# Rounds that turn two head groups at once, with six whole early products in each

### Which function is being tuned?

```python
# attention: B, H, S, D = 4, 8, 768, 48, a delta rule along S
for t in range(S):
    y[:, :, t] = einsum('bhd,bhde->bhe', q[:, :, t], state)
    v_old = einsum('bhde,bhd->bhe', state, kt)
    state = state + bt * einsum('bhd,bhe->bhde', kt, vt - v_old)      # kt: k normalised
# mixture: N, D, E, F = 3072, 384, 8, 1024; P from exp(logits - max), 8 rounds of row and column sums
logits = x @ w_gate
for e in range(E):
    out += P[:, e:e + 1] * (maximum(x @ w1[e], 0.0) @ w2[e])
# second layer: 384 -> 2048 -> 384
h = x @ w_in
return (h * (1.0 / (1.0 + exp(-1.702 * h)))) @ w_out
```

### What was edited?

A round takes one chunk of two head groups (the two streams are now independent of each other), rather than two chunks of one group, so both halves of a token tile are ready at the end of the round. A tile is transposed in the following round, and the logits of the first six blocks are computed in the rounds too; six tiles and two blocks are left for afterwards. Early groups begin at round 4 rather than 6, stand whole (nine products) at six of the eight places of a round, and number 144, of which 120 are in the rounds: half experts 0 to 3 have blocks 0, 1 and 2 early, the others blocks 0 and 1. The matmuls that only kept TensorE busy in the rounds without early groups become four at each of four places. The first transpose of each inverse goes from TensorE and ScalarE to one instruction of VectorE, the addition of the identity to a chunk's matrix (GpSimd) becomes a subtraction on VectorE, and part of the norms goes from VectorE to GpSimd. After the attention, five early groups stand between the transposes and the logits, three before the exponential, and 16 in the normalisations. All 24 tiles are no longer kept in one array: the last six are, and the transposed ones.

```diff
-BUSY_PRODUCT, BUSY_CORRECT, BUSY_OUTPUT = 10, 10, 4
-EARLY_BLOCKS = 2
-SLOTS = 6
-FIRST_TURN, FIRST_UP = 4, 6
-
-
-def early_slot(p, k):
-
-    if FIRST_TURN <= p <= FIRST_UP and k < 2:
-        return "turn", 2 * (p - FIRST_TURN) + k
-    if p == FIRST_UP:
-        return "up", k - 2
-    if p > FIRST_UP:
-        return "up", (p - FIRST_UP) * SLOTS + k - 2
+EARLY_FROM = 4
+UPS = 6
+BUSY = 4
+
+
+def early_passes(half_experts):
+
+    alone = [(hn, (0,)) for hn in range(4)]
+    both = [(hn, (0, 1)) for hn in range(4, half_experts)]
+    later = [(hn, (1, 2)) for hn in range(4)]
+    return alone + both + later
+
+
+def slots(p):
+
+    items = [None] * 8
+    if EARLY_FROM <= p < 24:
+        for k, at in enumerate((0, 1, 2, 3, 5, 7)):
+            items[at] = ("up", UPS * (p - EARLY_FROM) + k)
+    if 1 <= p <= 18:
+        items[4] = ("turn", p - 1)
+    if p % 3 == 1 and 4 <= p <= 19:
+        items[6] = ("logit", (p - 4) // 3)
+    if p % 3 == 2 and 5 <= p <= 20:
+        items[6] = ("flip", (p - 5) // 3)
+    return items
+
+
+def slot_before(p, at):
+
+    n = 8 * p + at - 2
+    while n >= 0:
+        if (item := slots(n // 8)[n % 8]) is not None:
+            return item
+        n -= 2
     return None
-
-
-def slot_before(p, k):
-
-    at = p * SLOTS + k - 2
-    return early_slot(at // SLOTS, at % SLOTS)
...
-    NPAIR = NCH // 2
-    PAIRS = NG * NPAIR
-    EARLY = E * NH * FC * EARLY_BLOCKS
-    IN_ATTENTION = (PAIRS - FIRST_UP) * SLOTS - 2
-    EARLY_TOK = EARLY_BLOCKS * TB
-    assert EARLY_TOK == S and IN_ATTENTION < EARLY
-    assert DM == KC * P and 2 * GH * D == DM and D <= DP and NPAIR == 3
+    PAIRS = NG // 2 * NCH
+    NSLOT = 3
+    PASSES = early_passes(E * NH)
+    EARLY_OF = [(i, hn, b, f) for i, (hn, blocks) in enumerate(PASSES) for b in blocks for f in range(FC)]
+    PASS_FIRST = [FC * sum(len(blocks) for _, blocks in PASSES[:i]) for i in range(len(PASSES) + 1)]
+    EARLY = len(EARLY_OF)
+    IN_ATTENTION = (PAIRS - EARLY_FROM) * UPS
+    ET = 18
+    EARLY_TOK = ET * P
+    RING = 3
+    assert NT == PAIRS and NT - ET == NCH and IN_ATTENTION < EARLY
...
+        def early_products(pe, n, b, parts):
+
+            i, hn, blk, f = EARLY_OF[n]
+            if 0 in parts:
+                pe.wait_ge(pool_w1e, KC * (i + 1))
+                if n < IN_ATTENTION:
+                    pe.wait_ge(dve_t, TT * (blk + 1))
+            for m in parts:
+                kc, (a, c) = m // len(PARTS), PARTS[m % len(PARTS)]
+                last = pe.matmul(bank[:, b, 0:TB], w1_hl[i % 2][:, a, kc, f * P:(f + 1) * P],
+                                 x_early[:, c, kc, blk * TB:(blk + 1) * TB], start=m == 0,
+                                 stop=m == KC * len(PARTS) - 1)
+            if KC * len(PARTS) - 1 in parts:
+                last.then_inc(pe_e, 1)
...
                     def turn_early(t, b):
 
-                        pe.wait_ge(act_yo, NCH + t + 1)
+                        pe.wait_ge(act_yo, 2 * t + 2)
                         for kc in range(KC):
-                            m = pe.transpose(bank[:, b, kc * P:(kc + 1) * P], x_tok[:, t, kc * P:(kc + 1) * P],
+                            m = pe.transpose(bank[:, b, kc * P:(kc + 1) * P], x_last[:, t % NCH, kc * P:(kc + 1) * P],
                                              ident[:, :])
                         m.then_inc(pe_t, 1)
 
-                    def body(G, i):
-                        ser, dbl, pre = (pair_of(G, i, n) for n in (0, 1, 2))
-
-                        def early(k, part):
-
-                            at = G * NPAIR + i
-                            if (item := early_slot(at, k)) is None:
+                    def logit_products(b, to):
+
+                        pe.wait_ge(dve_t, TT * (b + 1))
+                        pe.wait_ge(dve_gate, 2)
+                        for n, (a, c) in enumerate(PARTS):
+                            for kc in range(KC):
+                                m = pe.matmul(bank[0:E, to, 0:TB], gate_hl[:, a, kc, :],
+                                              x_early[:, c, kc, b * TB:(b + 1) * TB], start=n + kc == 0,
+                                              stop=n == len(PARTS) - 1 and kc == KC - 1)
+                        m.then_inc(pe_lt, 1)
+
+                    def logit_flip(b, to):
+
+                        pe.wait_ge(dve_lt, b + 1)
+                        for t in range(TT):
+                            m = pe.transpose(bank[:, to, t * E:(t + 1) * E], logit_a[0:E, t * P:(t + 1) * P],
+                                             ident[0:E, 0:E])
+                        m.then_inc(pe_logit, 1)
+
+                    def body(p):
+                        ser, dbl, pre = pair(p), pair(p + 1), pair(p + 2)
+
+                        def early(at, parts=range(9)):
+
+                            if (item := slots(p)[at]) is None:
+                                if -1 <= p < EARLY_FROM and at < 4:
+                                    for _ in range(BUSY):
+                                        pe.matmul(bank[:, BE + 1, 3 * P:4 * P], ident16[:, :], ident16[:, :],
+                                                  start=True, stop=True)
                                 return
-                            if part == 0 and (last := slot_before(at, k)) is not None:
-                                if last[0] == "turn":
-                                    pe.wait_ge(dve_t, last[1] + 1)
-                                else:
-                                    pe.wait_ge(act_e, last[1] + 1)
+                            if 0 in parts and (last := slot_before(p, at)) is not None:
+                                done = {"up": act_e, "turn": dve_t, "logit": dve_lt, "flip": act_logit}[last[0]]
+                                pe.wait_ge(done, last[1] + 1)
                             if item[0] == "up":
-                                early_part(pe, item[1], part, BE + k % 2)
-                            elif part == 0:
-                                turn_early(item[1], BE + k % 2)
-
-                        def levels(lev, what):
-                            if dbl is not None:
-                                g, c, p = dbl
-                                what(g, c, 2 * p, p, lev)
-                                what(g, c + 1, 2 * p + 1, p, lev)
-
-                        def prep(a, what, *more):
+                                early_products(pe, item[1], BE + at % 2, parts)
+                            elif item[0] == "turn":
+                                turn_early(item[1], BE + at % 2)
+                            elif item[0] == "logit":
+                                logit_products(item[1], BE + at % 2)
+                            else:
+                                logit_flip(item[1], BE + at % 2)
...
+                        level(level_y, 1, 0, 1)
+                        chain(key_state, 0)
+                        level(level_x, 1, 0, 1)
+                        gram(0)
+                        early(0)
+                        level(level_y, 2, 0, 1)
+                        chain(solve, 0)
+                        chain(key_state, 1)
+                        level(level_x, 2, 0)
+                        level(level_x, 2, 1)
+                        early(1)
+                        level(level_y, 3, 0, 1)
+                        chain(solve, 1)
+                        level(level_x, 3, 0, 1)
+                        chain(product, 0)
+                        level(level_y, 4, 0)
+                        early(2)
+                        level(level_y, 4, 1)
+                        gram(1)
+                        chain(product, 1)
+                        level(level_x, 4, 0, 1)
+                        chain(correct, 0)
+                        level(level_y, 5, 0)
+                        early(3)
+                        level(level_y, 5, 1)
+                        chain(correct, 1)
+                        level(level_x, 5, 0)
+                        early(4)
+                        level(level_x, 5, 1)
+                        early(5)
+                        chain(outputs, 0)
+                        level(level_y, 6, 0, 1)
+                        early(6)
+                        level(level_x, 6, 0, 1)
+                        chain(outputs, 1)
+                        early(7)
...
+                    def first_x(p, a):
+                        _, _, c, j = place(p, a)
+                        dve.wait_ge(pool_xt, 2 * j + 2)
+                        dve.transpose(x[:, c, :, :].rearrange("p u t -> p (u t)"),
+                                      xt[:, c, :, :].rearrange("p u t -> p (u t)")).then_inc(dve_x1, 1)
...
-                    def diagonal(g, c, j):
-
-                        pool.tensor_tensor(lp[:, c, :, 0:P], lp[:, c, :, 0:P],
-                                           mask[:, IDENT:IDENT + 1, :].to_broadcast([P, GH, P]), ALU.add
-                                           ).then_inc(pool_at, 1)
...
```

(147 more changed lines are left out.)

846 lines of the change are left out of this document (406 added, 440 removed).

### What did one profiled run look like?

The page is one execution under the profiler, slowest core; times in us unless marked ns, Lnnn a source line. Parts: engine busy times, 40 slices in busy tenths (PEclk is TensorE's granted clock), DMA queues, the critical chain, the costliest instruction groups (busy, mean ns, idle before and its releaser), DMA issues.

```text
span 2543.3 us, 42207 instructions
## 1 busy us (share of the span) xinstructions
PE 2470.5 (97%) x17923; PEld 2365.2 (93%) x17923; DVE 1022.6 (40%) x2181; ACT 665.3 (26%) x1457; POOL 839.5 (33%) x754
## 2 busy tenths in 40 slices
PE   5889999999899999999999999999999999999999
PEld 4778787888699999999999999999999999999999
DVE  4776656664453333333333333333333333323332
ACT  3344444444321111111111111111111123222222
POOL 4555555553141320232123023212311332443432
PEclk8999999999999999999999999999999999999999
DMA  2112333322220110010011001101100110000001
GB/s 79 45 58 89 109 106 109 106 86 96 69 81 26 50 50 25 26 50 26 26 50 50 25 26 50 40 29 33 51 26 25 50 50 1 26 13 13 13 20 56
DMA packets 96379, 124.59 MB, mean 49 GB/s; under 512 B 5184, under 2 KB 82240, under 8 KB 96192
## 3 DMA queue, kind: packets, MB, share of 16 engines
q1 hardware_dynamic: 96192, 121.90, 14.5%
HBM read 91.99 MB, written 29.88 MB: 48 GB/s over the span
## 4 chain that ended last, share of the span: by engine, by line
PE 73%; DVE 1%; ACT 0%; DMA 0%; issue 0%; SPq 0%; ACTq 0%; DVEq 0%
PE bank L1234 39%; PE bank L1205 32%; PE bank L181 1%; PE bank L1135 1%; PE bank L1181 0%; DVE colsum L1421 0%; DMA w_raw<-in_moe_w 0%; DVE h_raw L1339 0%; DVE x_rest L1345 0%; DVE route L1426 0%; ACT x_rest L1261 0%; PE bank L1121 0%; PE bank L1241 0%; ACT h_out L191 0%; DVE route L1414 0%
## 5 line engine op out<-in xcount | busy, mean ns | idle before, releaser
L1234 PE MATMUL bank<-w_hl,h_hl 128*128 128x384 f32 x5760 | 1019.7, 334 | 0.0
L1234 PEld LDWEIGHTS bank<-w_hl,h_hl 128*128 128x128 f32 x5760 | 1000.6, 188 | 0.0
L1205 PE MATMUL bank<-x_rest,w_hl 128*128 128x384 f32 x4320 | 784.9, 338 | 2.5 <-DVE h_hl L1361 1.9
L1205 PEld LDWEIGHTS bank<-x_rest,w_hl 128*128 128x128 f32 x4320 | 765.1, 188 | 3.1 <-DVE h_hl L1361 2.2
L1383 DVE SCALAR_TENSOR_TENSOR x_tok<-bank,route,x_tok 128x384 f32<-128x384 f32 x384 | 237.2, 618 | 517.6 <-PE bank L1234 517.6
L1291 ACT ACTIVATE h_hl<-bank 128x384 fp32r<-128x384 f32 x384 | 189.0, 492 | 967.7 <-PE bank L1205 967.7
L1085 POOL TENSOR_TENSOR h_hl<-h_raw,h_hl 128x384 fp32r<-128x384 f32 x128 | 126.1, 1017 | 934.0 <-ACT h_hl L1283 934.0
L1361 DVE SCALAR_TENSOR_TENSOR h_hl<-bank,h_hl 128x384 fp32r<-128x384 f32 x384 | 213.8, 558 | 434.2 <-ACT h_hl L1291 434.1
L181 PE MATMUL bank<-x_first,w_hl 128*128 128x384 f32 x1152 | 283.1, 364 | 0.5 <-ACT h_out L191 0.5
L1107 POOL TENSOR_TENSOR h_hl<-h_raw,h_hl 128x384 fp32r<-128x384 f32 x128 | 129.6, 1018 | 296.5 <-ACT h_hl L1301 296.5
L181 PEld LDWEIGHTS bank<-x_first,w_hl 128*128 128x128 f32 x1152 | 188.8, 192 | 11.5 <-issue 10.3
(11 more groups left out here) (116 smaller groups left out, 1853.9 us busy)
## 6 DMA issues: line engine op xcount, KB each, us to landing
w_raw<-in_moe_w SPq DMA_DIRECT2D x48, 768.0 KB, 5.0
h_early<-h_out SPq DMA_DIRECT2D x128, 192.0 KB, 1.9
h_raw<-h_early SPq DMA_DIRECT2D x32, 768.0 KB, 5.6
kq_t<-in_kq_rows SPq DMA_DIRECT2D x48, 256.0 KB, 3.1
kv<-in_kv_cols SPq DMA_DIRECT2D x24, 384.0 KB, 3.9
out<-x_tok SPq DMA_DIRECT2D x8, 576.0 KB, 3.0
w_raw<-in_moe_w_in SPq DMA_DIRECT2D x4, 768.0 KB, 4.6
w_raw<-in_moe_w_out SPq DMA_DIRECT2D x4, 768.0 KB, 4.5
```

The lines of the kernel that those rows point to most:

```text
L1205: m = pe.matmul(bank[:, f, 0:TB], w1_hl[hn % 2][:, a, kc, f * P:(f + 1) * P], x_at(c, kc, b * TB, TB), start=n + kc == 0, stop=n == len(PA ...
L1234: m = pe.matmul(bank[:, 4 + t, 0:DM], h_hl[:, s % 2, a, f, t * P:(t + 1) * P], w2_hl[hn % 2][:, c, f, :], start=n + f == 0, stop=n == len( ...
```

### What were the times without the change?

| | before |
|---|---|
| time, median of 3 runs | 2540.35 us (2540.01 to 2541.59) |
| the profiled execution's own time | 2545.07 us |
| its span | 2543.3 us |
| PE busy | 2470.5 us, 97% |
| VectorE / ScalarE / GpSimd busy | 1022.6 / 665.3 / 839.5 us |
| PE L181, early products, x1152 | 283.1 us, 364 ns each |
| PE L1205, products up, x4320 | 784.9 us, 338 ns each |
| PE L1234, products down, x5760 | 1019.7 us, 334 ns each |

### What was expected?

TensorE was taken to set the time. Half layers beginning 42 us sooner plus sixteen fewer groups in them, 25 us, sum to 67 us less: 2473 us, range 2450 to 2505 us.

### Did it help?

Run time went down by 2.2%.

The kernel takes 2484.35 us after the change (median of 4 runs, 2481.97 to 2485.46) against 2540.97 us before: 56.6 us less, ratio 0.9776, 95% interval 0.9759 to 0.9793.

What follows compares the result with a forecast made beforehand.

Steps and rivals of the forecast that it cites:

- the rounds without early groups: Latency-bound rounds before the early groups: 18 us each instead of 21 with two independent streams, and two fewer of them.
- 42 us: Start of the half layers: near 676 us instead of near 718 us, so 42 us sooner.
- where TensorE's work now stands: Whole kernel: what counts is when the gapless half layers begin and how much work is left for them; 67 us.
- the stretch behind the attention: Between attention and half layers: 24 groups take 40 us, the remaining transposes and logits about 15 us.
- the first rounds with groups: Counted among 20 rounds of about 25.3 us, the last ones lighter, 500 us together; attention ends near 621 us.
- the full rounds, those with six groups: Attention rounds with TensorE nearly saturated: about 25.3 us each instead of 26.3 us.
- the forecast's 1.9 us: Savings per full round: six whole groups 1.1 us, transposes gone 0.4 us, shorter waits about 0.4 us.
- its 1.0 us: Added to each full round: a tile's transpose and a share of the logits, 1.0 us.
- the two rows that it names: Profile times 399.2 and 425.5 us, taken as the span of two chunks, a full round of 26.3 us before.
- the early start's worth: Two fewer short rounds: the first full round begins near 121 us, where round 6 began near 176 us.
- The slower end that the forecast named: Uncovered mask and copy latencies: 3.5 us more waits in each of 20 rounds, about 2545 us; chance of slower 0.03.

### Why the forecast time was nearly right, and what it had wrong

The change made the kernel 56.6 us faster (2484.35 against 2540.97 us); the forecast was 67 us faster, 2473 us. The direction and the range held. That the time was met so closely is in part luck, since two terms missed on opposite sides: in the traces the half layers begin 20.1 us sooner and not 42 us, and they are 18 us shorter than the groups ahead explain, which the forecast did not have.

**The main cause of the gain, as forecast, is where TensorE's work now stands: it accounts for 45 of the 63 us between the two traces.** The attention takes about as long as before (643.4 us against 641.2 us) and holds 14 more early groups, 22 us of products. The stretch behind it, with the transposes, the logits and the normalisations, fell from 74.7 us with 22 groups to 52.3 us with 24, since most transposes and logits went into the rounds and the rest have groups between them: with the two extra groups counted at 1.56 us each, 25.5 us less. Together that is 22 - 2 + 25.5, about 45 us, and it is seen as 25.0 us of products (144) that the half layers no longer have and 20.1 us by which they begin sooner. It does not hang on the earlier start of the groups: with that put back to round 6, attention ended at 632.1 us with 108 groups in it instead of 106, the stretch behind it took 73.1 us with 36 groups instead of 22, and the half layers began at 705.18 us instead of 715.85 us. How this gain divides between the shorter rounds and the routing work taken into them is read from the traces; no run undid either alone.

**Right: the rounds without early groups.** The forecast was 18 us instead of 21; 18.0 us was measured. That it is not the filler left out was shown: with 16 instead of 48 filler products a round, the kernel before took 20.5 us a round and 2536.6 us in all. That it is the two independent streams, as forecast, fits, but the first transpose of each inverse went to VectorE and part of the norms to GpSimd in the same rounds, and neither was tried apart.

**Right: the stretch behind the attention.** 55 us were forecast, 52.3 measured. The start that it was compared with was read 2 us late: the half layers of the kernel before begin at 715.85 us, not near 718 us.

**Wrong: the first rounds with groups.** The forecast gave each of the 20 rounds with groups about 25.3 us, the last ones less, so that attention would end near 621 us, and it ended at 643.4 us. The step that failed took every round with groups for a full round limited by TensorE's work. The first four took 29.4 us each, 16.5 us more together than four of 25.3, because the first four half experts have only four early groups each: ScalarE waited 7.1 us for weight loads there, the copies of the inverse's levels behind that wait in its program came late, TensorE waited 8.6 us for them, and its granted clock fell. With groups begun at round 6 and no half expert of four groups, four such rounds took 105.7 us instead of 122.4 us and the kernel 2473.3 instead of 2490.4 us; TensorE's waits for the copies fell from 9.1 to 1.6 us in them. The granted clock of TensorE, a mean over the two levels of 1.2 and 2.4 GHz, was 0.84 and 0.92 in the two stretches of 50 us from 150 us on with those waits, and 0.97 and 1.00 without. The Trainium skill (TensorE: Matmul & The Clock Gate, "What's actually happening") says that the clock follows how busy TensorE has been recently; by that rule the fall is a result of the waits, and these two runs agree (0.90 against 0.98 over the four rounds).

**Wrong in size: the full rounds, those with six groups.** 25.3 us were forecast, 26.4 us measured from round 8 to round 21, 15 us over 14 rounds. About 4 us of that are two rounds of 27.5 and 28.7 us, in which the granted clock was 0.94 and 0.89; the others took 26.1 us. For the rest, whole products, the transposes gone and shorter waits saved less than the forecast's 1.9 us, or the added transposes and logits cost more than its 1.0 us; which was not separated. The 26.3 us that the forecast took for a full round before hold (26.35 us as a mean of 13), though the two rows that it names are of different lines, 26.0 us apart. The two misses in the rounds are 32 us together; attention ended only 22.4 us late, since the first groups began near 116 us instead of 121 us and the last two rounds took 40.4 us, 4 us less than the forecast left for them.

**Wrong: the early start's worth.** The forecast counted two short rounds fewer as a gain in themselves. But a short round takes 18 us and one with six groups 26 us or more, against 9.4 us of products in it. Begun at round 6 as before, the changed kernel took 2490.4 us: by the medians the start at round 4 is worth 6 us, and the intervals of the two kernels overlap, so that it may be less.

**Missed altogether: where the arrays lie.** The forecast took a product of the half layers to cost the same before and after. The change also moves these arrays and adds an unused one of 64 bytes per partition. With such an array put into the kernel before, which moves the arrays behind it and changes nothing else, it took 2528.6 us, 11.5 us less; with it taken out of the changed kernel, 2493.7 us, 9.3 us more. A block of 36 products with the transposed tiles took 6.36 us in the one placement and 6.24 us in the other. So a sixth to a fifth of the measured 56.6 us has nothing to do with the rounds, and it hid much of what the first rounds with groups cost. Of the 18 us in the traces it is 14 to 15; the rest is a wait of 1.85 us and a granted clock of 0.89 from 725 to 740 us in the one profiled execution of the kernel before.

The slower end that the forecast named, waits in every round that eat the gain, did not come: in the full rounds TensorE waited for the levels' copies 0.2 us at a time, 6.3 us in all from 260 to 600 us.

### What carries over to other kernels?

When an in-order engine both feeds the critical chain and splits freshly loaded weights, a late load can stop the chain, as it did here; count the time between the reuse of a raw buffer and its first reader for the shortest pass, not for the usual one. Before crediting a schedule with a gain, compare the start-to-start time of an untouched block in both traces: here a uniform 2% there (6.36 against 6.24 us) came from the arrays' placement. And price an earlier start of filler work by how much it lengthens the rounds that take it.

### What did the runs show of the hardware that had not been expected?

The same product of 384 columns started every 176.7 ns or every 173.3 ns at the same granted clock of 1.00 (6.36 and 6.24 us for 36), with a shift of 64 bytes in where arrays begin as the only change. Slow were x_rest in the kernel before and x_late in the changed kernel without its unused array, both with h_hl and w2_hl 64 bytes past a multiple of 128 as well; in the latter the products with an unmoved x_early and the products down were slower too, by about 0.02 us a block on the mean. Fast was x_early when it alone lay 64 bytes past a multiple of 128 (block of 6.24 us, 2486.3 us in all). The two slow arrays begin 64 bytes past a multiple of 256, the fast one 192 bytes past; whether that, or the pairing with the other arrays, decides is open.

The Trainium skill (SBUF — State Buffer, "Operand start alignment") says that an operand must start at a multiple of its element size. All placements here keep to that, since they are multiples of 64 bytes and an element has 4 bytes, and they differ in speed all the same, by 6.36 against 6.24 us a block.
